# Values of 66 even columns per head, the softmax floor added by the value product, the first mask ahead of the value sums, and more unread products

### What is the reference?

```python
k_sum = k.reshape(B, H, nb, block, D).max(axis=3)        # B 2, H 8, S 768, D 64, block 32
v_sum = v.reshape(B, H, nb, block, D).mean(axis=3)
scores_l = scale * q @ k.T                               # only |i - j| < 16
scores_s = scale * q @ k_sum.T + log(block)
scores_all = concat([where(mask_l, scores_l, -1e9), scores_s])
a = exp(scores_all - max(scores_all))
a = a / (sum(a) + 1e-09)
x = a @ concat([v, v_sum])
...                                                      # x: 1536 tokens of 512
x = moe(x)                                               # 8 experts of 192 tokens, relu(x @ w1[e]) @ w2[e]
h = x @ w_in; ...; out = layer_norm(h * softmax(h)) * g_ln @ w_out
```

### What was edited?

Four things. Each head's values have 66 columns where they had 65: one outer column of sums, one column more, and 64 values. The rows of the tail values that lie in the gap between local and summary probabilities hold the floor divided by the gap's 32 columns, in the columns of the sums, and the probabilities in the gap are 1 where they were 0, so the product adds the floor, and the separate addition on VectorE is gone. The first mask stands ahead of the first value sums. And TensorE has one more unread product before the first scores, two after each of the first two units' scores, and nine instead of five warm products before the first tokens are turned.

```diff
-VCOLS = 2 * D + 2
+VCOLS = 2 * D + 4
+VHALF = VCOLS // 2
+GAP = HEAD1 - COLS
...
-WARM_TURN, WARM_SEARCH, WARM_RANKS, WARM_ROWS, WARM_KEYS, WARM_TOKENS = 3, 48, 7, 5, 1, 5
+WARM_TURN, WARM_SEARCH, WARM_RANKS, WARM_ROWS, WARM_KEYS, WARM_TOKENS = 3, 48, 7, 5, 1, 9
+UNREAD = (2, 2)
...
-            pool.memset(prob[:, :, COLS:HEAD1], 0.0).then_inc(zeroed, 1)
+            pool.memset(prob[:, :, COLS:HEAD1], 1.0).then_inc(zeroed, 1)
...
-            pool.memset(vt_sb[0:D, :, :, 0:1], 1.0).then_inc(v_ones, 1)
+            pool.memset(vt_sb[TAIL:D, :, :, 0:VCOLS:VCOLS - 1], EPS_SM / GAP).then_inc(v_ones, 1)
+            pool.wait_ge(v_ones, 1)
+            pool.memset(vt_sb[0:D - GAP, :, :, 0:1], 1.0).then_inc(v_ones, 1)
...
                 for hh in range(2):
-                    cols = slice((D + 1) * hh, (D + 1) * hh + D + 1)
+                    cols = slice(VHALF * hh, VHALF * hh + VHALF)
                     mm = pe.matmul(o[:, cols], probT[:, w, 2 * hh, :], vm_sb[:, b, t, cols], start=False,
                                    stop=(hh == 1))
...
+            def unread(count):
+                for i in range(count):
+                    pe.matmul(pv[:, 0:P], gate_zero[:, 0:P], gate_zero[:, 0:P], start=True, stop=True)
+
             def step(u):
                 if u < UNITS:
                     scores(u)
+                if u < 2:
+                    unread(UNREAD[u])
                 if u == 1:
                     pe.wait_ge(in_const, 16)
                     turn_vsum(0)
...
-            pe.matmul(pv[:, 0:P], gate_zero[:, 0:P], gate_zero[:, 0:P], start=True, stop=True)
-            pe.matmul(pv[:, 0:P], gate_zero[:, 0:P], gate_zero[:, 0:P], start=True, stop=True)
+            unread(3)
...
-            def denominators(u, it):
+            def invert(u, it):
 
                 dve.wait_ge(pv_ready, u + 1 + LOOP_UN * it)
-                dve.tensor_scalar(dene[:, u % 2, :], pvo[u % 2][:, 0:VCOLS:VCOLS - 1], EPS_SM, None,
-                                  ALU.add).then_inc(dene_ready, 1)
-
-            def invert(u, it):
-                dve.wait_ge(dene_ready, u + 1 + LOOP_UN * it)
-                dve.reciprocal(rden[:, u % 2, :], dene[:, u % 2, :]).then_inc(rden_ready, 1)
+                dve.reciprocal(rden[:, u % 2, :], pvo[u % 2][:, 0:VCOLS:VCOLS - 1]).then_inc(rden_ready, 1)
...
                 if u < UNITS:
                     mask_scores(u, it)
+                    if u == 0:
+                        value_sum(0, it)
...
             last.then_inc(kmax_ready, 1)
-            value_sum(0, 0)
```

More of the change, by code:

```diff
@@ L214, in build @@
         prob = keys[:, 4 * COLS:4 * COLS + 2 * SCOLS].rearrange("p (s c) -> p s c", s=2)
-        dene = sb("dene", [P, 2, 2])
         rden = sb("rden", [P, 2, 2])
@@ L324, in build @@
         v_ones = sem("v_ones")
+        v_set = sem("v_set")
         kmax_ready = sem("kmax_ready")
@@ L344, in build @@
         logits_ready = sem("logits_ready")
-        dene_ready = sem("dene_ready")
         rden_ready = sem("rden_ready")
@@ L458, in load_values @@
                 sp.wait_ge(pv_ready, QT * (g - 1))
-            sp.dma_start(vm_sb[:, b, :, 1:1 + P], v_main[g].rearrange("p (t c) -> p t c", t=QT)).then_inc(in_v[b], 16)
+            sp.dma_start(vm_sb[:, b, :, 2:2 + P], v_main[g].rearrange("p (t c) -> p t c", t=QT)).then_inc(in_v[b], 16)
             if g == 0:
@@ L462, in load_values @@
             for h, row in enumerate((0, MROWS - TAIL)):
-                sp.dma_start(vt_sb[row:row + TAIL, b, :, 1 + h * D:1 + h * D + D],
+                sp.dma_start(vt_sb[row:row + TAIL, b, :, 2 + h * D:2 + h * D + D],
                              v_tail[g][h * TAIL:h * TAIL + TAIL].rearrange("p (t c) -> p t c", t=QT)
@@ L559, in value_summaries @@
                 for h, row in enumerate((TAIL, D)):
-                    cols = slice(1 + h * D, 1 + h * D + D)
+                    cols = slice(2 + h * D, 2 + h * D + D)
                     pool.tensor_copy(vt_sb[row:row + NBLK, g % 2, :, cols],
@@ L908, in values @@
                         pe.wait_ge(v_ones, 3)
+                        pe.wait_ge(v_set, 2)
                 pe.wait_ge(probT_ready, u + 1)
@@ L1324, in normalise @@
                 dve.tensor_tensor(xs[:, u % LOOP_UN, :].rearrange("p (h d) -> p h d", h=2),
-                                  pvo[s][:, 1:1 + P].rearrange("p (h d) -> p h d", h=2), r, ALU.mult).then_inc(x_ready, 1)
+                                  pvo[s][:, 2:2 + P].rearrange("p (h d) -> p h d", h=2), r, ALU.mult).then_inc(x_ready, 1)
             def step(u, it=0):
@@ L1339, in step @@
                 if 0 <= u - 3 < UNITS:
-                    denominators(u - 3, it)
                     invert(u - 3, it)
@@ L1344, in _ @@
             dve.memset(gate_zero, 0.0).then_inc(logits_zeroed, 1)
-            dve.memset(vm_sb[:, :, :, 0:VCOLS:VCOLS - 1], 1.0).then_inc(v_ones, 1)
+            dve.memset(vm_sb[:, :, :, 0:2], 1.0).then_inc(v_set, 1)
+            dve.memset(vm_sb[:, :, :, VCOLS - 2:VCOLS], 1.0).then_inc(v_set, 1)
             half = NBLK // 2
```

### What does the profiler show before the change?

How to read it: one execution, slowest core, us unless ns; L and a number is a source line. 1 busy time by engine, 2 the same in 40 slices (tenths; PEclk the granted TensorE clock), 3 DMA queues, 4 the chain that set the end, 5 groups by cost and what they waited for, 6 DMA issues and landing times.

```text
span 496.9 us, 8472 instructions
## 1 busy us (share of the span) xinstructions
PE 474.5 (95%) x3005; PEld 414.6 (83%) x3005; DVE 348.2 (70%) x1131; ACT 159.2 (32%) x325; POOL 136.0 (27%) x206
## 2 busy tenths in 40 slices
PE   7999999999989999999999999999999999999992
PEld 4777777788779989788989988998998899899871
DVE  4778888679889798999869779986975610400451
ACT  3666767730011211333213123322312330320340
POOL 6686666620130130061131014113103232010101
PEclk8899999999989999999999999999999999999997
DMA  8877774110180460063343046034205528000001
GB/s 284 288 243 252 240 236 148 34 33 1 53 311 7 150 222 1 0 232 161 107 163 145 1 170 221 15 127 167 108 0 193 200 80 313 0 22 0 1 22 42
DMA packets 30039, 62.02 MB, mean 125 GB/s; under 512 B 6576, under 2 KB 19760, under 8 KB 25904
## 3 DMA queue, kind: packets, MB, share of 16 engines
q0 software_dynamic: 6592, 39.85, 21.9%
q1 hardware_dynamic: 22400, 20.44, 12.9%
q10 hardware_dynamic: 1008, 1.22, 0.7%
HBM read 55.21 MB, written 6.29 MB: 124 GB/s over the span
## 4 chain that ended last, share of the span: by engine, by line
PE 79%; DVE 11%; issue 3%; DMA 3%; ACT 2%; POOL 0%; DVEq 0%; SPq 0%; ACTq 0%; POOLq 0%
PE psum L1082 17%; PE psum L1099 14%; PE psum L1164 5%; PE psum L1171 5%; PE psum L1165 4%; PE psum L1133 4%; PE psum L1134 4%; PE psum L1143 4%; PE psum L886 4%; PE psum L895 3%; PE psum L920 3%; DVE key_wide L1421 3%; PE psum L1111 2%; PE psum L917 2%; PE psum L1031 1%
## 5 line engine op out<-in xcount | busy, mean ns | idle before, releaser
L1421 DVE TENSOR_SCALAR_CACHE_REDUCE key_wide<-keys,thr 128x1536 bf16<-128x1536 f32 x49 | 88.7, 1810 | 1.2
L1099 PE MATMUL psum<-xs,w_sb 128*128 128x192 f32 x512 | 87.0, 328 | 0.0
L1082 PE MATMUL psum<-shared,w_sb 128*128 128x192 f32 x512 | 86.2, 330 | 0.0
L1082 PEld LDWEIGHTS psum<-shared,w_sb 128*128 128x128 f32 x512 | 85.0, 193 | 1.1 <-issue 0.6
L1099 PEld LDWEIGHTS psum<-xs,w_sb 128*128 128x128 f32 x512 | 83.0, 190 | 0.0
L655 POOL DMA_INDIRECT w_sb<-w,widx x32 | 31.4, 982 | 97.0 <-DVE widx L1501 89.2
L679 POOL TENSOR_TENSOR gain<-spread,cst 128x1 f32<-128x1 f32 x12 | 6.8, 568 | 163.2 <-DVE spread L1561 163.2
L1528 DVE TENSOR_TENSOR yT_lo<-psum,yT_hi 128x384 fp32r<-128x384 f32 x16 | 8.8, 554 | 51.5 <-ACT yT_hi L781 51.3
L1164 PE MATMUL psum<-wout_hi,turned_hi 128*128 128x512 f32 x96 | 38.6, 402 | 0.7 <-ACT turned_hi L781 0.7
L1133 PE MATMUL psum<-win_hi,yT_hi 128*128 128x512 f32 x96 | 38.5, 401 | 0.0
L738 ACT ACTIVATE keys<-keys,nmax 128x184 f32<-128x184 f32 x96 | 37.3, 438 | 3.6 <-DVE nmax L1302 3.4
(11 more groups left out here) (177 smaller groups left out, 811.3 us busy)
## 6 DMA issues: line engine op xcount, KB each, us to landing
shared<-vT SPq DMA_DIRECT2D x8, 384.0 KB, 6.3
shared<-v_main SPq DMA_DIRECT2D x8, 384.0 KB, 3.8
x_rows<-xs SPq DMA_DIRECT2D x8, 384.0 KB, 4.7
shared<-kT SPq DMA_DIRECT2D x7, 384.0 KB, 6.3
shared<-qT SPq DMA_DIRECT2D x7, 384.0 KB, 5.9
w_sb<-w_in SPq DMA_DIRECT2D x4, 512.0 KB, 5.3
w_sb<-w_out SPq DMA_DIRECT2D x8, 256.0 KB, 4.6
w_sb<-v_tail SPq DMA_DIRECT2D x16, 48.0 KB, 4.1
```

The costliest lines, as they stand in the source:

```text
L1082: mm = pe.matmul(turn[u % 2][:, i * CAP:(i + 1) * CAP], w1_sb[:, par, first:first + P], xT[:, c, :], start=(c == 0), stop=(c == KC - 1))
L1099: mm = pe.matmul(turn[u % 2][:, (d % 2) * CAP:(d % 2 + 1) * CAP], w2_sb[:, par, first:first + P], hT[:, c, :], start=(c == 0), stop=(c == ...
L1421: link(dve.tensor_scalar(hits, keys[:, :], cand, -float(CAP), ALU.is_ge, ALU.add, accum_out=count[:, :]))
```

### How long did it take before?

| | |
|---|---|
| median of 3 runs (lowest, highest) | 498.3 us (496.89, 500.4) |
| profiled execution, its time and its span | 498.9 us, 496.9 us |
| TensorE products busy | 474.5 us, 95% of the span |
| TensorE weight loads busy | 414.6 us, 83% |
| VectorE busy | 348.2 us, 70% |
| ScalarE busy | 159.2 us, 32% |
| GpSimd busy | 136.0 us, 27% |
| mean granted TensorE clock | 0.982 of full |

### What happened to the run time?

Change in run time: -0.64%.

| | before | after |
|---|---|---|
| median | 498.4 us (12 runs, 496.89 to 500.4) | 495.1 us (12 runs, 494.03 to 496.63) |
| profiled execution, time and span | 498.9 us, 496.9 us | 494.67 us, 492.9 us |
| TensorE products busy | 474.5 us | 473.4 us |
| VectorE busy | 348.2 us | 340.5 us |
| mean granted TensorE clock | 0.982 | 0.994 |

The ratio is 0.9936, with a 95% interval of 0.9918 to 0.9954. The forecast was 494.5 us in a range of 490.5 to 498, most likely within 1%. Timed again on another chip (first experiment) the ratio was 0.997 (0.9936 to 1.0005).

The account below looks back on a forecast made before the run. TensorE was taken to bound the kernel (474.5 of 496.9 us busy). Chain 1.3, first mask 0.4 and unread products 2.1 summed to 3.8 us, from 498.3 to 494.5 us, range 490.5 to 498.

Parts of the forecast that it names:

- The shorter chain: Attention, VectorE: without the floor's addition, 0.18 us less at each of seven value sums where TensorE waits, 1.3 us.
- slack: Attention, most units: VectorE finishes early, so losing the addition of 0.15 to 0.18 us there gains nothing.
- Even columns: Attention, TensorE's value products: 66 columns instead of 65; time hardly follows the columns, so nothing expected from the evenness.
- idle of 0.14 us of the weight loader: After each attention unit's last product: if odd counts cost something, 48 x 0.14 = 6.7 us, a faster end.
- The first mask: Start of attention: no longer behind the first value sum of 0.95 us, it brings the first units forward about 0.4 us.
- The unread products: First units and before the tokens: hold the clock full, two chances in three in each place, 0.65 x (1.8 + 1.4) = 2.1 us.
- 0.65 x 1.8 for the first units: Half clock from about 8.6 to 15.0 us costs about 1.8 us; products avoid it with about two chances in three.
- 0.65 x 1.4 for the tokens: Half clock at 145 us: full clock saves 1.7 us, less 0.3 for delaying the turn; about two chances in three.
- two slow periods of its trace: First units at half clock: they take 2.9 and 2.3 us against 1.7 later, about 1.8 us in all.
- The one fall in the first hidden product: First hidden product at 145 us: about 3.4 us at clock 0.50; at full clock 1.7 us less.

Follow-up runs that it names:

- first experiment: The changed kernel unaltered, timed again on another chip against the kernel before: 495.89 us against 497.4, ratio 0.997 (0.9936 to 1.0005).

### Why was the prediction right, and where only its sum was?

**The main cause.** The change took 3.3 us off the median (498.4 to 495.1 us, by its interval 2.3 to 4.1), and 1.5 us when both kernels were timed on a second chip, with an interval that takes in 0. What every trace shows is the addition that left VectorE's chain. From the scores of unit 8 to the end of the attention the kernel took 82.56 us before (in two traces), 81.13 us after, and 82.69 us with the addition alone put back, which also brought the median to 497.38 us. From unit 4 to unit 8, with TensorE at full clock, it took 7.56 to 7.59 us with the addition in three traces and 7.20 to 7.23 without in five. That is 1.4 and 0.4, 1.8 us of the 3.3. The rest lies in the first units and no timing of a single edit shows whose it is. The traces give about 1.0 us of it to the added products at the start, less 0.3 us for those ahead of the tokens; the order of the first mask showed no gain from unit 4 on at full clock. A least-squares fit to 233 runs on record, with one term for each chip and each edit, agrees: 1.3 us for the addition (give or take 0.7), 0.7 for the first added products (0.7), 0.6 for the order (0.8), and nothing for the four before the tokens (a loss of 0.2, give or take 0.7).

**The shorter chain: right in place, and somewhat larger than said.** The prediction put the addition's 0.18 us at the one unit in six in which VectorE's value sum makes TensorE wait, seven times, 1.3 us. Measured: 1.8 us. Six of the seven value sums lie between unit 8 and the end of the attention, and there such a unit takes 2.41 us for 2.64. The last stretch, behind the scores of the last unit, gave another 0.13 us (7.61 for 7.74) that the prediction had not named, and units 4 to 8, where the seventh sum lies, 0.4. In the other units from there on the chain was slack, as predicted: they take 1.72 us, or 2.05 with the gate's logits, before and after. VectorE lost 7.7 us of busy time in all, and only where it was waited for did that reach the end.

**Even columns: right, nothing.** With 65 columns per head and all else as changed the same part took 81.08 us, and 65 or 66 columns took 261 ns in the mean. These products and their weight loads start 0.11 us apart at full clock, however few columns follow. The prediction read an idle of 0.14 us of the weight loader after each unit's last product as a possible price of odd counts. It stayed with 66 columns: the next unit's loads start 0.59 us after the first of these four with 65 and with 66. The Trainium skill (TensorE: Matmul & The Clock Gate, section on LDWEIGHTS) has the load's time depend on the columns of the weights alone, 107 ns for 128 of them at its rate; the trace's 0.11 us at full clock agrees, and by that rule one column more or less in the values changes nothing. At half clock the products of 65 columns start 0.21 us apart, which that one rate doesn't give.

**The first mask: right in sign, wrong in mechanism.** The prediction gave it 0.4 us, because the value sum of 0.95 us stood ahead of it. In the profiled execution before, that cost nothing: after the change the first mask starts at 6.99 us, released by the arrival of its own data, and it had started at 6.95. What the old order costs is the landing of the first values. With the sum ahead of the mask it began at 5.73, 6.08, 6.67, 7.01 and 7.47 us in five traces, and the scores of unit 1 at 7.12, 7.44, 8.03, 8.37 and 8.84, always 1.36 to 1.39 us later. With the mask first they began at 7.02 to 7.88 us in nine traces. The means are 7.96 and 7.34 us: 0.6 us. From unit 4 on this lead is gone if the clock is full: unit 4 waits for the second pair's keys, and it began 1.37 us behind the start of their maximum with the sum first (in one trace), and 1.36 to 1.37 with the mask first (in five). Where TensorE ran at half clock it was 1.64 to 2.70 us with either order. In times, without any added products, the kernel took 0.9944 of before with the mask first (0.9917 to 0.9972) and 0.999 with the sum first (0.9958 to 1.0023); with the products the same step is 0.9936 to 0.9966, or nothing on the other chip (0.997). So 0 to 2 us, on different chips, and the times alone don't settle it.

**The unread products: about right at the start, wrong at the tokens.** The prediction gave them 2.1 of its 3.8 us, 0.65 x 1.8 for the first units and 0.65 x 1.4 for the tokens. It took two stretches at half clock in one trace for a property of the program, and priced them as if TensorE bound all through.
- *At the start the slow stretch does come back.* Between unit 1 and unit 8 TensorE ran at half clock in all five traces of kernels without the added products there, and in two of the nine with them. It is another stretch each time, from 3.4 us to 10.2 us long, and two of the five show only in the starts of the products. Two of the five have the mask first and three the sum, so the order of the mask is not the reason. What it cost is read from two spans: from the keys' maximum to unit 4 (1.37 us at full clock) and from unit 4 to unit 8 (7.20, or 7.57 with the addition). In the five traces the excess is 0.3, 0.4, 1.3, 1.8 and 2.8 us, 1.3 in the mean; in the nine it is 0.3 in the mean. So the products gave 1.0 us by the traces, for 1.2 predicted.
- *The price of one fall was too high.* The prediction set the two slow periods of its trace (2.9 and 2.3 us) against 1.7 and got 1.8 us. At full clock they take 2.7 and 1.6, since the first is a wait for the second pair's keys, which leaves 0.9; with all of the slow stretch the cost in that trace is 1.3. A fall inside that wait, from 8.7 to 12.1 us, cost 0.3 us; one just behind it, from 13.0 to 16.4, cost 1.2 (8.44 for 7.20 us between units 4 and 8).
- *At the tokens the products did nothing.* Behind the warm products the clock stayed full in all eight traces with nine, but also in five of the six with five. Three other traces have a fall at 134.6 to 142.3 us; each begins with the second turning of keys, ahead of these products, which therefore could not prevent it. The one fall in the first hidden product did cost what was predicted: from the second turning of keys to the end it took 358.68 us, against 356.97 to 357.24 in four traces with five products and no fall there, 1.4 to 1.7 us. It was one execution's.
- *They have a price.* With nine ahead of the tokens these are turned 3.89 us after the first, with five 2.44 to 3.77 us in five traces at full clock there. From the second turning of keys to the end it is 357.1 us in the mean with five and 357.4 with nine, in the traces without a fall.

The timings neither confirm nor refute the 1.0 us. With the first added products alone taken out the kernel took 495.88 us, for 495.89 with them on the same chip; without any added product it took 0.9944 of before, for 0.9936 with all; and the kernel before with the added products alone took 0.9974 (0.9939 to 1.0009). No median gives them more than 1.4 us, for the 2.1 predicted.

The Trainium skill (the same page, section Terms) prices time at a low clock at half of it where the clock is half. The trace agrees for the hidden product (3.4 us, 1.4 to 1.7 lost), and not for the 3.4 us in front of the keys, where 0.3 was lost. The page's remark that the moment of the change varies between runs of one kernel (section "What's actually happening") agrees with these traces: the first change to full clock came between 4.2 and 16.3 us.

So the total of 3.8 us was near 3.3 in part by luck: 0.9 us were counted for tokens whose products cost 0.3, and the chain was worth 0.5 more than said. The traces' sum is 1.8 + 1.0 - 0.3 = 2.5 us, inside the interval of the first timing and near its lower end. What stays open is what else, if anything, made the first timing 3.3, the order of the mask or the luck of the landings.

### What carries over to other kernels?

An operation on the second engine is worth what it takes off the unit in which the first one waits, times how often that comes: here 0.2 us seven times and a little beside, out of 7.7 us of work removed. A stretch at a low clock in one profile is a sample: take a second profile before paying for it with unread products, look whether the engine would have waited there anyway, and compare the time of equal products, since the row of the granted clock can miss the first stretch. At a kernel's start put first the operation whose data is there first; moving the first key maximum behind a mask that didn't need those keys brought unit 8 forward by 1.1 us in one trace.

### What was not expected of the hardware?

- The row of the granted clock showed 1.00 while equal products took 0.98 us instead of 0.58, up to 13.8 and 16.3 us in two traces. Such a trace passes for one at full clock.
- The same transfer of the first values, issued at about 1.3 us, let its reader start at 5.73 to 7.47 us in different executions, a spread as large as all the effects studied at the start.
- At full clock the first tokens were ready to be turned from 2.44 us after the first warm product to 3.77 us, so the number of warm products that just fills this wait differs from run to run.
- The mean granted clock of a run told its time for one kernel and not for the other. On one chip five runs of the changed kernel at 0.993 or 0.994 have a median of 493.95 us, and seven at 0.990 or less one of 496.12. Runs of the kernel before at 0.989 took 496.0 to 496.5 us on that chip, and runs at 0.993 took 496.8 to 497.6 us. The mean is taken from the same row and leaves out the first stretch too; whether that explains the difference was not tested.
